# Layer 2 of an attention + two-MLP kernel: fewer VectorE sums a pair, the sums T1 to T4 on VectorE, weight parts spread differently

### What is the reference?

```python
x = block-causal attention of q, k, v          # 2304 tokens x 512
x = moe_ref(x, moe_w_in, moe_w_out)            # layer 1: h = x @ w_in; g = h * sigmoid(h); g @ w_out

def _moe2_ref(x, w_in, w_out):                 # layer 2, 512 -> 2048 -> 512
    h = x @ w_in
    g = h * (1.0 / (1.0 + np.exp(-1.702 * h)))
    return (g @ w_out).astype(np.float32)
```

### Which lines change?

- The seven products of a pair run in another order and accumulate in other PSUM banks. Three VectorE sums a pair are left of five; ScalarE makes three copies a pair out of PSUM (it made one), and one quarter is gated straight from PSUM.
- The sums T1 to T4 of the gated quarters (sum1 to sum4, 128 x 768, eight a stage) run on VectorE, not on GpSimd.
- In the even stages eight of the fourteen takes of an output product are copies on ScalarE; six are sums on VectorE.
- GpSimd keeps four of the low parts of the x forms a span (it had five), VectorE three; GpSimd's are in two pieces each.
- The 64 weight parts: before, 5 parts per 4 chunks up to chunk 63, then 2 a chunk for chunks 64 to 73; after, 3 per 2 chunks up to chunk 63, then 1 a chunk for chunks 64 to 73.
- FILL, the number of layer 1 output steps behind each product of pair 0, and the semaphores follow the new order.

```diff
--- before.py
+++ after.py
@@ -99,10 +99,12 @@
 B11, T2, B21, T3, T1, T4, B22 = range(7)
 NPROD = len(PRODUCTS)
 
-BANK_OF = (0, 1, 0, 1, 2, 1, 2)
-ADDED = (False, False, True, False, False, True, True)
-
-FILL = (0, 2, 2, 3, 3, 3, 11)
+M1, M6, M2, M7, M5, M4, M3 = range(7)
+ADDED = (False, True, False, True, False, True, True)
+
+TURN = ((M2, 0), (M5, 0), (M6, 0), (M4, -1), (M7, 0), (M1, 1), (M3, 0))
+
+FILL = (2, 2, 3, 2, 3, 3, 9)
 
 
 GROUP = 4
@@ -114,29 +116,33 @@
 
 
 
-ORDER = ((A11, 0), (A12, 2), (S2, 0), (S3, 1), (S1, 1), (S4, 3), (A22, 2))
-IN_R = (False, True, False, False, True, True, False)
-AFRESH = (True, True, False, False, True, False, False)
-BEFORE = (6, 5, 0, 2, 1, 4, 3)
-TARGET = ((0, 0), (0, 0), (0, 1), (1, 1), (1, 1), (0, 1), (1, 0))
-TOUCHED = (1, 0, 5, 4, 3, 2, 6)
-
-
-SUM_OF = {2: (2, 4), 3: (1, 3), 4: (7, 8), 6: (5, 6)}
+ORDER = ((A11, 0), (S2, 0), (A12, 2), (S3, 1), (S1, 1), (S4, 3), (A22, 2))
+IN_R = (False, False, True, False, True, True, False)
+AFRESH = (True, False, True, False, True, False, False)
+BEFORE = (6, 0, 5, 1, 2, 4, 3)
+TARGET = ((0, 0), (0, 1), (0, 0), (1, 1), (1, 1), (0, 1), (1, 0))
+TOUCHED = (2, 5, 0, 4, 3, 1, 6)
+
+COPIED = (0, 1, 3, 6)
+SUMMED = (2, 4, 5)
+ADDS = 2 * (len(SUMMED) + NPROD)
+
+
+
+SUM_OF = {1: (2, 4), 3: (1, 3), 4: (7, 8), 6: (5, 6)}
...
-GATED = (0, 3, 2, 1)
-
-
-POOL_LOWS = (1, 2, 3, 4, 5)
+POOL_LOWS = (M2, M5, M6, M7)
+DVE_LOWS = (M1, M3, M4)
+FORM_TURN = (M1, M2, M5, M6, M7, M3, M4)
 
 PARTS = ((A11, A12), (A22, S1), (S2, S3), (S4,))
 
 NPART = 2 * len(PARTS) * PAIRS
 FREE = (NTILES - 1) * NF
-EARLY = (FREE - AGAIN) * 5 // 4
-PART_AT = [AGAIN + 4 * m // 5 if m < EARLY else FREE + (m - EARLY) // 2 for m in range(NPART)]
+EARLY = (FREE - AGAIN) * 3 // 2
+PART_AT = [AGAIN + 2 * m // 3 if m < EARLY else FREE + m - EARLY for m in range(NPART)]
...
-                nc.gpsimd.tensor_tensor(g_duo(k, 1, d), g_duo(k, 3, d), g_duo(k, 1, d), ALU.subtract).then_inc(s_bs, 1)
-
-            def sum2(k, d):
-
-                pool.wait_ge(s_bs, SUMS * k + (1, 3)[d])
-                pool.wait_ge(s_bl, HALVES * k + d + 1)
-                nc.gpsimd.tensor_tensor(g_duo(k, 0, d), g_duo(k, 0, d), g_duo(k, 1, d), ALU.add).then_inc(s_bs, 1)
-
-            def sum4(k, d):
-
-                pool.wait_ge(s_bs, SUMS * k + (2, 4)[d])
-                pool.wait_ge(s_bl, HALVES * k + 2 + d + 1)
-                nc.gpsimd.tensor_tensor(g_duo(k, 2, d), g_duo(k, 2, d), g_duo(k, 0, d), ALU.subtract).then_inc(s_bs, 1)
-
-            def sum1(k, d):
-
-                pool.wait_ge(s_bl, HALVES * k + 6 + d + 1)
-                nc.gpsimd.tensor_tensor(g_duo(k, 1, d), g_duo(k, 3, d), g_duo(k, 0, d), ALU.subtract).then_inc(s_bs, 1)
-
             def add_form(u, i):
                 f = (T3, T1, T2, T4)[i]
                 if i == 0:
                     pool.wait_ge(s_ea, 2 * NTILES)
...
@@ -880,22 +904,11 @@
                     if PART_AT[m] == c:
                         split_part(m)
 
-            for k in range(STAGES):
-                sum3(k, 0)
-                u = (k + 1) // 2
-                if k % 2 and u < SPAN:
-                    for i in POOL_LOWS:
-                        form_low(u, i)
-                sum2(k, 0)
-                sum3(k, 1)
-                sum2(k, 1)
-                sum4(k, 0)
-                sum4(k, 1)
-                sum1(k, 0)
-                sum1(k, 1)
-                if k % 2 == 0 and u + 1 < SPAN:
-                    for i in range(4):
-                        add_form(u + 1, i)
+            for u in range(1, SPAN):
+                for i in range(4):
+                    add_form(u, i)
+                for i in POOL_LOWS:
+                    form_low(u, i)
 
 
...
                 if j == 0:
                     form_split(pe, u, i)
                 pe.wait_ge(s_wf[f], 16 * (n + 1))
-                if i == 0 and n:
-                    pe.wait_ge(s_ga, 4 * n - 3)
-                if i == 1 and n == 0:
+                if i == M1 and n == 1:
+                    pe.wait_ge(s_g, NCHUNK)
+                if i == M1 and n > 1:
+                    pe.wait_ge(s_ga[2], n - 1)
+                if i == M2 and n == 0:
                     pe.wait_ge(s_g, NCHUNK - 1)
-                if i == 1 and n:
-                    pe.wait_ge(s_u, 5 * n - 1)
-                if i == 2:
-                    pe.wait_ge(s_u1, n + 1)
-                if i == 3:
-                    pe.wait_ge(s_u, 5 * n + 1)
-                if i == 4 and n:
-                    pe.wait_ge(s_u, 5 * n)
-                if i == 5:
-                    pe.wait_ge(s_u, 5 * n + 2)
-                if i == 6:
-                    pe.wait_ge(s_u, 5 * n + 3)
-                dst = bank_h[BANK_OF[i]]
+                if i in (M2, M5) and n:
+                    pe.wait_ge(s_c11 if i == M2 else s_c12, n)
+                if i == M6:
+                    pe.wait_ge(s_c11, n + 1)
+                if i == M7:
+                    pe.wait_ge(s_u2, n + 1)
+                if i in (M3, M4):
+                    pe.wait_ge(s_c22, n + 1)
+                dst = bank_of(n, i)
                 for k in range(2):
                     hi, lo = (w_form[:, f, x, P * k:P * k + P] for x in range(2))
                     nc.tensor.matmul(dst, lo, x_form[:, i, 0, k, :], start=(k == 0 and not ADDED[i]), stop=False,
@@ -1084,7 +1095,7 @@
                     nc.tensor.matmul(dst, hi, x_form[:, i, 0, k, :], start=False, stop=False, skip_group_check=True)
...
+                    if i in (T3, T1, T2, T4):
+                        act.wait_ge(s_tf, 4 + 8 * (u - 1) + 2 * (T3, T1, T2, T4).index(i) + 2)
+                else:
+                    act.wait_ge(s_tf, 4 if i >= T4 else 3)
                 nc.scalar.activation(x_form[:, i, 0, :, :], t_form(u, i), ACT.Copy).then_inc(s_fh, 1)
 
             def keep(n):
-                act.wait_ge(s_pr, NPROD * n + 1)
+                act.wait_ge(s_pm[M6], n + 1)
                 if n:
-                    act.wait_ge(s_u, 5 * n - 4)
-                nc.scalar.activation(u1[:, :], bank_h[0], ACT.Copy).then_inc(s_u1, 1)
-
-            def tanh(n, i):
-                if i == 0:
-                    act.wait_ge(s_pr, NPROD * n + 3)
-                else:
-                    act.wait_ge(s_u, 5 * n + 2 + i)
-                if 4 * n + i >= 2:
-                    act.wait_ge(s_ga, 4 * n + i - 1)
-                nc.scalar.activation(tanhs[i % 2][:, :], gate_in(n, i), ACT.Tanh, scale=0.5 * ALPHA).then_inc(s_th, 1)
+                    act.wait_ge(s_c12, n)
+                nc.scalar.activation(u2[:, :], bank_p[n % 2], ACT.Copy).then_inc(s_u2, 1)
+
+            def keep1(n):
+                act.wait_ge(s_pm[M1], n + 1)
+                if n:
+                    act.wait_ge(s_c22, n)
...
+                    if n:
+                        act.wait_ge(s_ga[2], n)
+                nc.scalar.activation(tanh_of(x), gate_in(n, x), ACT.Tanh, scale=0.5 * ALPHA).then_inc(s_th[x], 1)
+
+            def copy_product(k, f, b):
+                product_of(act, k, f, b)
+                if f == 0 and b == 0:
+                    forms_split(act, k // 2)
+                nc.scalar.activation(y_of(k, f, b), bank_b(f, b), ACT.Copy).then_inc(s_ba, 1)
 
             def high(half):
...
-                if i == 1:
-                    dve.wait_ge(s_pr, NPROD * n + 4)
-                    nc.vector.tensor_tensor(g_of(n, 3), u2[:, :], bank_h[1], ALU.add).then_inc(s_u, 1)
-                if i == 2:
-                    dve.wait_ge(s_pr, NPROD * n + 5)
-                    dve.wait_ge(s_u, 5 * n + 2)
-                    nc.vector.tensor_tensor(g_of(n, 3), g_of(n, 3), bank_h[2], ALU.add).then_inc(s_u, 1)
-                if i == 3:
-                    dve.wait_ge(s_pr, NPROD * n + 6)
-                    nc.vector.tensor_tensor(g_of(n, 2), u2[:, :], bank_h[1], ALU.add).then_inc(s_u, 1)
-                if i == 4:
-                    dve.wait_ge(s_pr, NPROD * n + 7)
-                    nc.vector.tensor_tensor(g_of(n, 1), u2[:, :], bank_h[2], ALU.add).then_inc(s_u, 1)
-
-            def gate2(n, i):
-                dve.wait_ge(s_th, 4 * n + i + 1)
-                nc.vector.scalar_tensor_tensor(g_of(n, GATED[i]), tanhs[i % 2][:, :], 1.0, gate_in(n, i),
-                                               ALU.add, ALU.mult).then_inc(s_ga, 1)
+                    nc.vector.tensor_tensor(g_of(n, 0), u15[:, :], bank_r1, ALU.add).then_inc(s_c11, 1)
+                if i == M7:
+                    dve.wait_ge(s_pm[M7], n + 1)
+                    dve.wait_ge(s_u5, n + 1)
+                    nc.vector.tensor_tensor(g_of(n, 3), u15[:, :], bank_p[n % 2], ALU.add).then_inc(s_c22, 1)
...
+                nc.vector.tensor_tensor(g_duo(k, 0, d), g_duo(k, 0, d), g_duo(k, 1, d), ALU.add).then_inc(s_bs, 1)
+
+            def sum4(k, d):
+                dve.wait_ge(s_bl, HALVES * k + 4 + d + 1)
+                nc.vector.tensor_tensor(g_duo(k, 2, d), g_duo(k, 2, d), g_duo(k, 0, d), ALU.subtract).then_inc(s_bs, 1)
+
```

(185 more changed lines are left out.)

62 lines of the change are left out of this document (41 added, 21 removed).

### What does the profiler show before the change?

The page is one execution under the profiler, slowest core; times in us unless marked ns, Lnnn a source line. Parts: engine busy times, 40 slices in busy tenths (PEclk is TensorE's granted clock), DMA queues, the critical chain, the costliest instruction groups (busy, mean ns, idle before and its releaser), DMA issues.

```text
span 944.9 us, 15048 instructions
## 1 busy us (share of the span) xinstructions
PE 912.1 (97%) x5304; PEld 803.9 (85%) x5304; DVE 606.1 (64%) x1177; ACT 398.6 (42%) x836; POOL 487.6 (52%) x554
## 2 busy tenths in 40 slices
PE   8999999999999999999999689898999989999998
PEld 7988877788777877788788569898999989999997
DVE  5776756676666756666345215788766678766776
ACT  5777643445444544444223113334433335333332
POOL 6999348664666546657747530353621437304141
PEclk9999999999999999999999999999999999999999
DMA  8555686795879647886445855976677866779754
GB/s 248 165 153 172 207 282 206 242 334 160 269 276 311 212 147 243 287 289 243 154 168 209 295 220 168 361 262 211 225 252 242 315 211 225 258 257 319 247 170 145
DMA packets 82922, 221.06 MB, mean 234 GB/s; under 512 B 7712, under 2 KB 9760, under 8 KB 76960
## 3 DMA queue, kind: packets, MB, share of 16 engines
q1 hardware_dynamic: 82416, 219.38, 70.3%
q10 hardware_dynamic: 432, 0.72, 0.2%
HBM read 165.68 MB, written 50.86 MB: 229 GB/s over the span
## 4 chain that ended last, share of the span: by engine, by line
PE 76%; POOL 5%; DVE 5%; DMA 4%; issue 1%; SPq 0%; POOLq 0%; DVEq 0%
PE ps_y L1112 16%; PE ps_y L1050 16%; PE ps_h L1033 5%; PE ps_h L1035 5%; PE ps_h L1034 5%; PE ps_a L1012 4%; PE ps_a L1000 3%; PE ps_a L1082 3%; PE ps_a L1085 3%; PE ps_a L1084 3%; DMA o_split<-stage 3%; PE ps_h L1082 2%; PE ps_h L1085 2%; PE ps_h L1084 2%; DVE b_lo L1510 2%; POOL stage L817 2%
## 5 line engine op out<-in xcount | busy, mean ns | idle before, releaser
L1050 PE MATMUL ps_y<-g_hi,w_hl 128*128 128x512 f32 (+1 forms) x640 | 189.4, 378 | 0.0
L1112 PE MATMUL ps_y<-b_hi,w_out 128*128 128x384 f32 x672 | 172.3, 337 | 5.5 <-DVE x_f L1524 3.9
L1112 PEld LDWEIGHTS ps_y<-b_hi,w_out 128*128 128x128 f32 x672 | 122.0, 189 | 7.1 <-DVE x_f L1524 4.5
L1449 DVE SCALAR_TENSOR_TENSOR g_f<-g_f,ps_h 128x512 f32<-128x512 f32 x63 | 43.3, 687 | 129.8 <-ACT g_f L1233 129.4
L1050 PEld LDWEIGHTS ps_y<-g_hi,w_hl 128*128 128x128 f32 x640 | 112.1, 189 | 16.5 <-DVE g_lo L1454 0.2
L1033 PE MATMUL ps_h<-x_hi,w_hl 128*128 128x512 f32 (+1 forms) x284 | 113.4, 399 | 11.1 <-DMA w_hl<-w_split 11.0
L1233 ACT ACTIVATE g_f<-ps_h 128x512 f32<-128x512 f32 (+1 forms) x71 | 40.9, 576 | 194.4 <-PE ps_h L1035 194.1
L1050 PE MATMUL ps_y<-g_lo,w_hl 128*128 128x512 f32 (+1 forms) x320 | 118.3, 370 | 0.0
L1112 PE MATMUL ps_y<-b_lo,w_out 128*128 128x384 f32 x336 | 113.1, 336 | 0.0
L1035 PE MATMUL ps_h<-x_lo,w_hl 128*128 128x512 f32 (+1 forms) x284 | 108.8, 383 | 0.0
L1034 PE MATMUL ps_h<-x_hi,w_hl 128*128 128x512 f32 (+1 forms) x284 | 108.6, 382 | 0.0
(11 more groups left out here) (167 smaller groups left out, 1997.3 us busy)
## 6 DMA issues: line engine op xcount, KB each, us to landing
w_form<-f_split SPq DMA_DIRECT2D x168, 256.0 KB, 4.2
w_out<-o_split SPq DMA_DIRECT2D x42, 1024.0 KB, 6.2
w_hl<-w_split SPq DMA_DIRECT2D x30, 1024.0 KB, 7.6
w_raw<-w_chunks SPq DMA_DIRECT2D x42, 512.0 KB, 4.7
w_split<-w_hl SPq DMA_DIRECT2D x16, 1024.0 KB, 7.6
f_split<-stage SPq DMA_DIRECT2D x24, 512.0 KB, 4.6
o_split<-stage SPq DMA_DIRECT2D x24, 512.0 KB, 2.9
k_raw<-kT SPq DMA_DIRECT2D x28, 288.0 KB, 7.0
```

The costliest lines, as they stand in the source:

```text
L1050: last = nc.tensor.matmul(bank_y(t, k), lhs, rhs, start=(part == 0 and f == 0 and (t > 0 or k % 2 == 0)), stop=(part == 2 and f == NF - 1) ...
L1112: last = nc.tensor.matmul(bank_b(f, b), lhs, rhs, start=AFRESH[f] and d == 0 and p == 0 and part == 0, stop=(d == 1 and p == 1 and part == ...
```

### How long did it take before?

| | us |
|---|---|
| median of 3 runs | 952.1 (948.8 to 952.15) |
| profiled execution, its own time | 946.69 |
| its span | 944.9 |
| TensorE busy | 912.1 (97%) |
| VectorE busy | 606.1 (64%) |
| GpSimd busy | 487.6 (52%) |
| ScalarE busy | 398.6 (42%) |
| granted TensorE clock, mean | 0.991 |
| one VectorE sum (line 1486) or copy (line 1524) out of PSUM, mean, from 560 us on | 0.55 |

### What did the forecast say?

The prediction took TensorE to bound the kernel, so only its idle and slow-clocked time could be won. Its terms summed as 952 - 12 + 1 - 8 = 933 us, range 924 to 943, with chance 0.91 of faster.

### Faster or slower?

The edit saved 3.4% of the run time.

The changed kernel takes 918.8 us in the median of 4 runs (917.9 to 919.6), the kernel before 951.2 us (948.8 to 952.2): a ratio of 0.9663, 95% interval 0.9641 to 0.9685, 32.4 us faster. The span of its profiled execution is 917.0 us, its own time 918.77 us.

The account below looks back on a forecast made before the run.

Parts of the forecast that it names:

- layer 2's loss: Layer 2, where a token span changes: dips lose 18 us in all; half is taken as won, minus 8 us.
- the loss in layer 1's last tile: Layer 1's last tile: late w_hl loads hold TensorE; with one weight part a chunk this nearly vanishes, minus 12 us.
- plus 1 us for the parts moved earlier: Layer 1's earlier chunks: nine weight parts moved there find TensorE without waits; plus 1 us allowed.
- 68 missing matmuls: Layer 1's last tile, 520 to 560 us: matmuls lost to waits and a clock of 0.91, about 15 us.
- VectorE ends lighter: Layer 2: VectorE drops 40 us of sums and copies, gains 46 us of sums; gates and low parts shorten over 20 us.
- a second reason of the prediction: Layer 2: sums T1 to T4 no longer queue behind GpSimd's low parts; part of the minus 8 us.
- The way to the other side: Layer 2: two VectorE sums ahead of the next product's add, plus fill waits, cost 20 us, near 959 us; slower: 0.03.

Follow-up runs that it names:

- run 3047: Not a run label: a count of matmuls; up to 500 us the kernel before and the changed kernel have both run 3047 matmuls.

### Why was the prediction wrong?

The change forecast was 952 to 933 us, with 924 as the lower bound; measured were 951.2 to 918.8 us. The direction and both places were right. Two steps failed: layer 2's loss was halved without a reason, and the loss in layer 1's last tile was booked too low.

The kernel became faster for two reasons of about equal size. With the weight parts (layer 2's weights, which GpSimd prepares while layer 1 runs) spread thinner, TensorE no longer waits in layer 1's last tile for that layer's weights w_hl: 16.4 us. In layer 2 VectorE, which GpSimd's long instructions had held up, no longer comes late for TensorE: 16.2 us.

**The main cause, first half: the weight parts in layer 1's last tile.** The step said: TensorE is held there because GpSimd makes two weight parts a chunk and SyncE, whose one list waits for their stores, issues the w_hl loads late; minus 12 us, plus 1 us for the parts moved earlier. The cause is shown: with the old spread put back alone the new kernel takes 935.2 us and waits 13.3 us for w_hl; with the new spread alone the old kernel takes 935.0 us and has no such wait. The size was off: 16.4 and 16.2 to 16.7 us (from 951.2 or 951.7) against the 11 us booked. The prediction had itself counted 68 missing matmuls, 15 us, in that dip (the traces gave 15.7), and then booked little more than the 11.0 us of waits. The 1 us for parts moved into earlier chunks did not come: both kernels have run 3047 matmuls by 500 us. The timed kernel before also lay 4.5 us above its profiled execution (951.2 against 946.7), which the sum did not treat as part of the loss; with the old spread the runs scatter (946.1 to 954.2, 934.4 to 938.8), with the new one they hardly do (934.6 to 935.9, 917.9 to 919.6).

"Issued late" was right, but not as a matter of place in the list: with each load moved ahead of the stores of its chunk the kernel took 957.0 us, 5 us more. Two parts need about 10.5 us, a chunk 5.44 us, and the list falls behind whatever stands first in it. Whether GpSimd's own work or the landing of its stores sets those 10.5 us is open. The two wait for each other: from 495 to 565 us of the kernel before SyncE waits 45.8 us for GpSimd's parts and never for TensorE, while GpSimd is busy 35 of the 55 us from 497 us on and waits 16.7 us in all for its stores to land.

**The main cause, second half: VectorE held up by GpSimd in layer 2.** The step said: dips of 18 us in all where a span of tokens changes, as gates (the product with the tanh) take 913 ns beside GpSimd; VectorE ends lighter, and half of the 18 us returns, minus 8 us. That VectorE was held up beside GpSimd was right, and halving the loss was the step that failed: layer 2's part of the change is worth 935.0 - 918.8 = 16.2 us (367.3 against 353.5 us, 13.8 us, in the two traces behind layer 1's last matmul). The cut by half had no row behind it. The trace shows why nearly all returned: the dips had one main cause, VectorE coming 2 to 3 us too late for TensorE where GpSimd ran four or five 128 x 768 instructions on end and each VectorE instruction with two SBUF inputs took 1.9 to 2.6 us, not 0.55 or 0.95. TensorE needs only that backlog to shrink under its slack, not VectorE to be idle. The cleanest proof is the kernel before with the new spread and GpSimd's instructions of layer 2 in halves: 917.95 us, so a shorter hold alone gives 16 to 17 us, without any of the new order, copies or moved sums.

**What moving the T sums gave.** The prediction expected VectorE to end lighter, since 46 us of sums come and 40 us go, and over 20 us of stretching end. So it did: behind layer 1's last matmul VectorE's busy time fell from 264.4 to 250.9 us, 13.5 us, about the 14 us of that sum. Over the whole kernel it fell by 9 us only (606.1 to 597.1): ahead of that matmul VectorE was busy 4.5 us longer, which the prediction had not counted. The move by itself is worth no more than 5.3 us: with the T sums back on GpSimd, in whole pieces, the new kernel took 924.1 us and its gates on g_odd 930 ns. That bounds a second reason of the prediction too, that the T sums no longer queue behind GpSimd's low parts: in this kernel they queue again, and the stretch from 640 to 680 us still had 226 matmuls (192 in the kernel before). The other 11 us of layer 2 come from the rest, the fewer sums, the copies on ScalarE and the new order, though which of these was not taken apart. That the new kernel's halved form pieces have no part in it, with the T sums on VectorE, is shown: whole and late again, they left it at 918.2 us. Both ways, shorter GpSimd instructions or fewer VectorE ones beside them, reach the same 918 us; they do not add up, as the new kernel with both took 918.8 us.

**The way to the other side.** It was feared that VectorE, in order, would hold up the add that the next product waits for, for 20 us in all. The trace has no wait for that add. It has waits for a gate on VectorE, 2.5 us in four pieces. The new fill of layer 2 is slightly longer, 27.3 against 26.4 us from layer 1's last matmul to the first output product.

**The range.** Its lower bound of 924 left 9 us for two terms that were both trimmed from losses the prediction had counted at 15 and 18 us. 951.2 - 15 - 18 = 918.2 us, the full count, is near what was measured, in part by luck: the two parts came to 16.4 and 16.2 us, one above its count and one below.

### What carries over to other kernels?

Where the trace attributes a dip to one cause and the change takes that cause away, count the whole dip, idle time and slow clock, by missing matmuls; trim it only where a row shows what will hold on.

When VectorE and GpSimd both work on SBUF, look at the length of single GpSimd instructions before moving work: the means hide it, the timeline shows VectorE's instructions growing to GpSimd's. Cutting GpSimd's in two cost a few lines here and gave 16 to 17 us, as much as a rewrite of the stage.

A queue served in order runs at the pace of its slowest producer; changing places in it did not help here, as that producer was asked for more per step than a step lasts.

### What did the runs show of the hardware?

A VectorE instruction of 128 x 384 with two SBUF inputs took 0.55 us alone and up to 2.20 us beside GpSimd's 128 x 768 instructions, one of 128 x 768 took 0.95 and up to 2.60 us; with one input from PSUM the sums stayed at 0.54 to 0.56 us in the same stretch. GpSimd's 128 x 768 sum took 1.85 us undisturbed and its two halves 1.99 us together, so the cut costs about 0.07 us a piece.

The granted clock fell in and just behind TensorE's gaps. Its mean was 0.91 in both 20 us slices of the dip before, 0.73 in the slice where the kernel with the w_hl loads ahead of the stores had a wait of 10.1 us, and 1.00 through the same stretch once the gaps were gone. Behind that wait of 10.1 us a 128 x 512 matmul took 0.63 us, and 0.39 to 0.40 us again some 6 us later. Not every gap did this: in the kernel before, matmuls behind a wait of 3.8 us took 0.63 us, those behind one of 3.4 us 0.40 us.
